# Attention into routed experts on one Trainium2 core: the last attention rows ahead of the last choices, fewer spare products, and the first expert rows loaded before the window tables, as two halves from two queues

## The chip, the cores and the metric

The kernel runs on one core of one Trainium2 chip. The metric is the device time of one launch in microseconds (us), the median of several runs; lower is better. The engines are called by the names of the profile: PE (TensorE), DVE (VectorE), ACT (ScalarE), POOL (GpSimd) and SP (SyncE), which only issues DMAs here.

## The reference

Three stages follow each other, all in float32.

```python
# 1. linear attention with decay: B=4, H=8, S=768, D=48
for t in range(S):
    y[:, :, t] = einsum(r[t], state + u * k[t] v[t])
    state = w * state + k[t] v[t]
x = y.transpose(0, 2, 1, 3).reshape(3072, 384)
# 2. one expert of 8 for each token, F1=1024
logits = x @ w_gate;  e_idx = argmax(logits);  gate_w = softmax(logits)[e_idx]
eom = sigmoid(x @ w_output_gate)
out[mask] = gate_w * eom[:, e] * (relu(x[mask] @ w1[e]) @ w2[e])
# 3. a gated layer over all tokens, F2=1536
return (silu(x @ w_gate) * (x @ w_val)) @ w_out
```

## The kernel before

**Attention.** The 768 positions are cut into 6 chunks of 128 (`CH`), and with 4 batches that makes 24 steps (`STEPS`), i = 0 to 23. A step's scores, its state and its output rows come from PE; POOL scales the keys, ACT copies and decays, DVE masks and adds. The last operation of a step is `attention_rows(i)` on DVE (L670), which waits for the step's last product (the semaphore `y_mm`, L1120) and writes `x_out`. After it PE turns the rows (`logits_turn`, L1057), ACT copies them to `a_xT` (L888), PE makes 16 logits for each token (`logits_mm`, L1065), and ACT copies those to `logits` (L892).

**Routing.** The steps form seven groups: five of 4 steps and, out of the last chunk, two of 2 steps (steps 20 and 21 are group 5, steps 22 and 23 group 6). Three DVE functions route a group: `choose(g)` (L705 to L722) finds each token's expert; `give_shares(g)` (L743 to L753) makes the factor of each row after ACT's two exponentials (L909, L910); `place(g)` (L729 to L737) reads from PE how many tokens with the same expert stand ahead (`ranks(g)`, three products, L1075 to L1077) and writes the row's place, `slot_i`. ACT then scales the rows (L915), and POOL scatters them to the table `x_sorted` in device memory (`store_rows`, L552, one indirect DMA for each step, on semaphore `x_stored`).

**Handover.** After group 6, PE adds up the counts of the experts (L1141), and DVE makes tables out of them (L777 to L820): which window of 416 rows belongs to which expert, where it starts and ends. The last of them sets `tables_made`. There are up to 16 windows. All engines read the number of windows out of a table (`last_window`, L335).

**Experts.** For each window SP loads 416 rows of `x_sorted` into `xg` (104 partitions, 4 rows in each, `load_rows`, L447; `xg_in` counts), PE turns them (`rows_turn`, L1154, 12 products), ACT and DVE split them in a high and a low part (L950, L825), and PE does `up` and `down` as three passes (L1145 to L1147) over 8 chunks of weights. Rows of window j+1 are turned while window j is computed, behind `up(j, 4)`, in PE's program order. Window 0 begins always at row 0. SP's queue at the handover is in this order:

```python
            sp.wait_ge(tables_made, 1)
            end = last_window(sp)
            ...
            sp.wait_ge(x_stored, 16 * STEPS)
            load_rows(0)
            put_tokens(0, 0)
            fill_behind(1)
```

`put_tokens` waits for the rows and writes their token numbers to memory (L453), `fill_behind` writes zeros behind the next expert's rows (L420), then come the first 4 chunks of the next expert's weights (L412, L415) and `next_rows(1)`, the load for window 1. POOL and ACT split the weights (L531, L897).

**Spare products.** `stay_warm(n, bank)` (L1025) makes PE multiply a unit matrix n times and throws the result away, so that the engine isn't idle. There are 8 of them ahead of `ranks(6)` (`WARM_RANKS`), 30 after the counts (`WARM_ROWS`) and 4 after the first rows are turned (`WARM_FIRST`). In the trace each stands as two matmuls.

The gated layer of stage 3 follows when the last window is done.

Of the kernel before, what the change touches and what calls it, by code (L numbers as in the profile page):

```python
# [48 lines left out]
def build(nc, r, k, v, w, u, w_gate, w_output_gate, w1, w2, w_ff_gate, w_ff_val, w_ff_out, out):  # L49
# [46 lines left out]
    with ExitStack() as ctx:  # L96
# [246 lines left out]
        def heads(t):  # L343
            return t.rearrange("p (h d) -> p h d", h=H)

        def x_rows(i):
            return x_out[:, i, :]

# [36 lines left out]
        PAIR_AT = (8, 9, 10)  # L385

        WARM_TABLES, WARM_ATTENTION = 7, 15
        WARM_RANKS, WARM_ROWS, WARM_FIRST = 8, 30, 4

        @block.sync  # L390
        def _(sp):
# [18 lines left out]
            def load_chunk(e, f):  # L410
                land = raw[:, f % RAW, :]
                sp.dma_start(land[:, 0:KC * P].rearrange("p (c f) -> p c f", c=KC),  # L412
                             w1[bass.ds(e, 1), :, f * P:(f + 1) * P].rearrange("o (c p) f -> p (o c) f", p=P)
                             ).then_inc(raw_in[f % RAW], 16)
                sp.dma_start(land[:, KC * P:WC],  # L415
                             w2[bass.ds(e, 1), f * P:(f + 1) * P, :].rearrange("o p n -> p (o n)")
                             ).then_inc(raw_in[f % RAW], 16)
# [10 lines left out]
            for c in range(1, CH):  # L428
                for b in range(B):
                    i = B * (c - 1) + b  # L430
                    sp.wait_ge(ruk_made, i + 1)
                    sp.wait_ge(bonus_done, i + 1)
                    sp.wait_ge(y_mm, i + 1)
                    load_qkv(c, b)
                    if c == 1 and b == 0:
                        fill(0)
                    if c == 2:
                        sp.wait_ge(w_split, b + 1)
                        load_chunk(0, RAW + b)
            sp.wait_ge(tables_made, 1)  # L440
            end = last_window(sp)

# [1 line left out]
                return sp.value_load(window_expert[0:1, bass.ds(j, 1)], min_val=0, max_val=E - 1)  # L444

            def load_rows(row):
                sp.dma_start(xg[0:WP, :, :], x_sorted[bass.ds(row, W), :].rearrange("(t p) n -> p t n", p=WP)  # L447
                             ).then_inc(xg_in, 16)

            def put_tokens(j, col):  # L450

                sp.wait_ge(xg_in, 16 * (j + 1))
                sp.dma_start(token_at[bass.ds(col, W), 0:1].rearrange("(t p) o -> p t o", p=WP),  # L453
                             xg[0:WP, :, ROW - 1:ROW].bitcast(I32),
                             allow_slow_non_contiguous=True).then_inc(tokens_put, 16)
# [12 lines left out]
                sp.wait_ge(tokens_put, put_due)  # L468
                load_rows(row)

            sp.wait_ge(x_stored, 16 * STEPS)
            load_rows(0)
            put_tokens(0, 0)
            fill_behind(1)
            e = expert_of(1)
# [119 lines left out]
        def _(dve):  # L595
# [78 lines left out]
            def done(ins):  # L674
                ins.then_inc(route_step, 1)
                steps[0] += 1
# [23 lines left out]
            def choose(g):  # L700

                first, n = GROUPS[g]
                gate_l = logits[:, first:first + n, 0:E]
                dve.wait_ge(logit_copied, first + n)
                done(dve.tensor_reduce(best[:, 0:n], gate_l, AX.X, ALU.max))  # L705
                settle()
                wait(dve, exps_made, 2 * g)
                dve.tensor_tensor(shifted[:, 0:n, :], gate_l, best[:, 0:n].unsqueeze(2).to_broadcast([P, n, E]),
                                  ALU.subtract).then_inc(shares_asked, 1)
                done(dve.tensor_tensor(is_best[:, 0:n, :], gate_l, best[:, 0:n].unsqueeze(2).to_broadcast([P, n, E]),  # L710
                                       ALU.is_equal))
                settle()
                done(dve.tensor_tensor(ranked[:, 0:n, :], is_best[:, 0:n, :],
                                       rank_w[:].unsqueeze(1).to_broadcast([P, n, E]), ALU.mult))
                settle()
                done(dve.tensor_reduce(best_rank[:, 0:n], ranked[:, 0:n, :], AX.X, ALU.max))
                settle()
                wait(dve, ranks_mm, g)
                done(dve.tensor_tensor(chosen_by[n][:], best_rank[:, 0:n].unsqueeze(1).to_broadcast([P, E, n]),
                                       rank_w[:].unsqueeze(2).to_broadcast([P, E, n]), ALU.is_equal))  # L720
                settle()
                dve.tensor_tensor_scan(flat(run_by[n][:]), flat(keep_by[n][:]), flat(chosen_by[n][:]), 0.0,  # L722
                                       ALU.mult, ALU.add).then_inc(chosen_made, 1)
# [32 lines left out]
            for i in range(STEPS):  # L756
                attention_step(i)
                if i == 0:
                    set_routing_up()
                for g, (first, n) in enumerate(GROUPS):  # L760
                    if i == first + n - 1 + RANK_AFTER:
                        give_shares(g)
                        place(g)
                if i == STEPS - 1:
                    choose(len(GROUPS) - 2)
                attention_rows(i)
                for g, (first, n) in enumerate(GROUPS[:CH - 1]):
                    if i == first + n - 1 + CHOOSE_AFTER:
                        choose(g)
            give_shares(len(GROUPS) - 2)  # L770
            place(len(GROUPS) - 2)
            choose(len(GROUPS) - 1)
# [1 line left out]
            place(len(GROUPS) - 1)  # L774

            dve.wait_ge(counts_mm, 1)
            done(dve.tensor_tensor(count[:], bank[6][:, 0:E], region_f[:], ALU.subtract))  # L777
            settle()
            done(dve.tensor_tensor(count_cmp[:], count[:].unsqueeze(2).to_broadcast([P, E, E]),
                                   edge_f[:].unsqueeze(1).to_broadcast([P, E, E]), ALU.is_gt))  # L780
# [99 lines left out]
        def _(act_e):  # L880
# [32 lines left out]
            def scale_rows(i):  # L913
                act_e.wait_ge(shares_made, group_of(i) + 1)
                act_e.activation(x_rows(i)[:, 0:DM], x_rows(i)[:, 0:DM], ACT.Copy,  # L915
                                 scale=share[:, i:i + 1]).then_inc(x_scaled, 1)
# [27 lines left out]
            first, n = GROUPS[-1]  # L944
            for i in range(first, first + n):
                scale_rows(i)

            def x_hi(j, c):
                act_e.wait_ge(xs_turned, KC * j + c + 1)
# [72 lines left out]
        def _(pe):  # L1022
# [109 lines left out]
                attention_step(i)  # L1132
            logits_mm(STEPS - 2)
            logits_turn(STEPS - 1)
            ranks(len(GROUPS) - 2)
            logits_mm(STEPS - 1)

            stay_warm(WARM_RANKS, bank[0])
            ranks(len(GROUPS) - 1)
            pe.wait_ge(ranks_read, len(GROUPS))  # L1140
            pe.matmul(bank[6][:, 0:E], ones[:], seen[:], start=True, stop=True).then_inc(counts_mm, 1)  # L1141
            stay_warm(WARM_ROWS, bank[0])

            def three_passes(ps, a_hi, a_lo, b_hi_, b_lo_, first, last):
# [3 lines left out]

            def rows_turn(j, c):
                if c == 0:  # L1150
                    pe.wait_ge(xg_in, 16 * (j + 1))
                wait(pe, x_lo_made, KC * (j - 1) + (c + 1))
                for t in range(WT):
                    mm = pe.transpose(bank[5 + c][:, t * WP:(t + 1) * WP], xg[0:WP, t, c * P:(c + 1) * P],  # L1154
                                      ident[0:WP, 0:WP])
                mm.then_inc(xs_turned, 1)
# [104 lines left out]
```

## Time and profile before

| | before |
|---|---|
| median of 3 runs | 880.84 us (879.64 to 881.88) |
| the profiled execution | 883.9 us, of which span 881.7 us |
| PE busy | 839.0 us, 95% of the span |
| DVE, ACT, POOL busy | 35%, 32%, 31% |
| mean granted clock of PE | 0.979 |

The span runs from the first to the last instruction; the time of the execution has 2.2 us around it. Busy time of PE is that of matmuls, which overlap. In the chain that ended last, PE has 86% of the span and DVE 7%.

### The profile page before, as it was taken

How to read it: one execution, taken by the hardware profiler on the slowest of the kernel's cores; microseconds unless marked ns; L12 is line 12 of the kernel's file. 1: busy time of each engine (PE TensorE's matmuls, PEld its weight loads, DVE VectorE, ACT ScalarE, POOL GpSimd, SP SyncE). 2: the span in 40 equal slices, each digit the busy share in tenths (PEclk: the TensorE clock that was granted, in tenths of full speed). 3: DMA queues.
4: the chain of work that ended last, by engine and by line, in shares of the span. 5: the costliest groups of instructions: out<-in, count | busy, mean ns of one | idle time of the engine just before them, and what ended most of it. 6: DMA issues, size and time to landing. Idle time of an engine off the chain costs nothing.

```text
span 881.7 us, 16027 instructions
## 1 busy us (share of the span) xinstructions
PE 839.0 (95%) x6056; PEld 763.5 (87%) x6056; DVE 313.0 (35%) x601; ACT 285.9 (32%) x559; POOL 275.5 (31%) x209
## 2 busy tenths in 40 slices
PE   7977998789999999999899999999999999999995
PEld 6876888789999999999788888888888888888885
DVE  6988878632222222221322222322322231222221
ACT  1634444313444444443433212221221222122111
POOL 5857867204555555546242100010010001001001
PEclk9998999779999999999999999999999999999999
DMA  9955564155665467545120000000000000000000
GB/s 186 188 127 137 111 135 101 55 130 149 173 161 144 131 179 177 142 124 163 54 55 0 24 14 1 1 36 0 0 36 0 0 0 36 0 0 36 0 1 37
DMA packets 138889, 67.05 MB, mean 76 GB/s; under 512 B 86232, under 2 KB 136536, under 8 KB 138840
## 3 DMA queue, kind: packets, MB, share of 16 engines
q1 hardware_dynamic: 135768, 56.91, 26.9%
q0 software_dynamic: 3072, 9.45, 2.9%
q8 instruction: 34, 0.56, 0.3%
q14 instruction: 15, 0.12, 0.0%
HBM read 51.76 MB, written 14.59 MB: 75 GB/s over the span
## 4 chain that ended last, share of the span: by engine, by line
PE 86%; DVE 7%; issue 2%; DMA 2%; SPq 1%; another core or an unknown queue 0%; POOL 0%; ACT 0%; POOLq 0%; DVEq 0%
PE bank L1145 25%; PE bank L1147 25%; PE bank L1146 25%; PE bank L1120 2%; PE bank L1099 2%; PE bank L1089 2%; DMA xg<-x_sorted 1%; PE bank L1038 1%; PE bank L1057 1%; PE bank L1043 1%; DVE attn L646 1%; PE bank L1112 1%; PE bank L1154 1%; PE bank L1025 1%; DVE rT L638 1%
## 5 line engine op out<-in xcount | busy, mean ns | idle before, releaser
L531 POOL TENSOR_TENSOR w_lo<-raw,w_hi 128x768 fp32r<-128x768 f32 x64 | 117.9, 1842 | 118.0 <-ACT w_hi L897 118.0
L865 DVE TENSOR_TENSOR act<-silu,bank 128x512 f32<-128x512 f32 x72 | 49.5, 688 | 287.4 <-PE bank L1147 276.7
L584 POOL DMA_INDIRECT out_dram<-o_out,sorted_token x24 | 23.5, 980 | 380.1 <-ACT o_out L1004 374.6
L1146 PE MATMUL bank<-bT,f_hi_late 128*128 (+1 forms) x288 | 112.8, 392 | 0.0
L1147 PE MATMUL bank<-bT,f_lo_late 128*128 (+1 forms) x288 | 112.8, 392 | 0.0
L1145 PE MATMUL bank<-bT,f_hi_late 128*128 (+1 forms) x288 | 112.1, 389 | 0.0
L996 ACT ACTIVATE silu<-bank 128x512 f32<-128x512 f32 x72 | 43.1, 598 | 175.6 <-PE bank L1147 175.6
L998 ACT CAST act_hi<-act 128x512 fp32r<-128x512 f32 x72 | 44.7, 621 | 157.4 <-DVE act L865 157.4
L830 DVE SCALAR_TENSOR_TENSOR h_lo<-bank,h_hi 128x416 fp32r<-128x416 f32 x64 | 37.9, 592 | 149.8 <-ACT h_hi L955 149.8
L955 ACT ACTIVATE h_hi<-bank 128x416 fp32r<-128x416 f32 x64 | 33.2, 518 | 128.2 <-PE bank L1147 128.2
L1145 PE MATMUL bank<-h_hi,w_hi 128*128 128x416 f32 x192 | 69.2, 360 | 0.0
L1145 PE MATMUL bank<-xT_hi,w_hi 128*128 (+1 forms) x192 | 67.6, 352 | 0.0
L1147 PE MATMUL bank<-xT_hi,w_lo 128*128 (+1 forms) x192 | 67.6, 352 | 0.0
L1146 PE MATMUL bank<-h_lo,w_hi 128*128 128x416 f32 x192 | 67.5, 352 | 0.0
L867 DVE TENSOR_TENSOR act_lo<-act,act_hi 128x512 fp32r<-128x512 f32 x72 | 49.9, 693 | 49.5 <-ACT act_hi L998 48.8
L1147 PE MATMUL bank<-h_hi,w_lo 128*128 128x416 f32 x192 | 67.3, 351 | 0.0
L1146 PE MATMUL bank<-xT_lo,w_hi 128*128 (+1 forms) x192 | 67.1, 349 | 0.0
L1145 PE MATMUL bank<-f_hi_late,act_hi 128*128 128x384 f32 x192 | 64.8, 337 | 0.1
L1147 PE MATMUL bank<-f_hi_late,act_lo 128*128 128x384 f32 x192 | 64.8, 337 | 0.0
L1146 PE MATMUL bank<-f_lo_late,act_hi 128*128 128x384 f32 x192 | 64.5, 336 | 0.0
L1147 PEld LDWEIGHTS bank<-bT,f_lo_late 128*128 128x128 f32 x288 | 54.0, 188 | 11.4
L1145 PEld LDWEIGHTS bank<-bT,f_hi_late 128*128 128x128 f32 x288 | 54.1, 188 | 10.1
(168 smaller groups left out, 1642.4 us busy)
## 6 DMA issues: line engine op xcount, KB each, us to landing
raw<-in_moe_w_dram SPq DMA_DIRECT2D x128, 192.0 KB, 3.5
x_sorted<-zeros SPq DMA_DIRECT2D x8, 625.6 KB
xg<-x_sorted SPq DMA_DIRECT2D x8, 625.6 KB
k_in<-in_k_dram SPq DMA_DIRECT2D x24, 192.0 KB
r_in<-in_r_dram SPq DMA_DIRECT2D x24, 192.0 KB
v_in<-in_v_dram SPq DMA_DIRECT2D x24, 192.0 KB
raw<-in_moe_w_gate_dram SPq DMA_DIRECT2D x12, 192.0 KB, 2.6
raw<-in_moe_w_val_dram SPq DMA_DIRECT2D x12, 192.0 KB, 2.8
```

The costliest lines, as they stand in the source:

```text
L531: pool.tensor_tensor(w_lo[:, f, :], raw[:, f % RAW, 0:WC], w_hi[:, f, :].bitcast(F32), ALU.subtract).then_inc(w_split, 1)
L584: pool.indirect_dma_start(out[:, :], bass.IndirectOffsetOnAxis(sorted_token[:, m * BT + t:m * BT + t + 1].bitcast(U32), 0), o_out[:, t, :] ...
L830: dve.scalar_tensor_tensor(h_lo[:, f % 4, :], bank[f % 2][:, 0:W], 0.0, h_hi[:, f % 4, :].bitcast(F32), ALU.max, ALU.subtract).then_inc(h_ ...
L865: dve.tensor_tensor(act[:, par, :], silu[:, par, :], bank[1][:], ALU.mult).then_inc(act_made, 1)
L867: dve.tensor_tensor(act_lo[:, par, :], act[:, par, :], act_hi[:, par, :].bitcast(F32), ALU.subtract).then_inc(act_lo_made, 1)
L955: act_e.activation(h_hi[:, f % 4, :], bank[f % 2][:, 0:W], ACT.Relu).then_inc(h_hi_made, 1)
L996: act_e.activation(silu[:, par, :], bank[0][:], ACT.Silu).then_inc(silu_made, 1)
L998: act_e.copy(act_hi[:, par, :], act[:, par, :]).then_inc(act_hi_made, 1)
L1089: mm = pe.matmul(bank[2 + half][:, q * P:(q + 1) * P], head_rows(kT, half, q), head_rows(rT, half, q), start=True, stop=True)
L1145: pe.matmul(ps, a_hi, b_hi_, start=first, stop=False)
L1146: pe.matmul(ps, a_hi, b_lo_, start=False, stop=False)
L1147: return pe.matmul(ps, a_lo, b_hi_, start=False, stop=last)
```

## The change

It has four parts. `attention_rows(23)` now stands ahead of `choose(5)` on DVE, and `logits_mm(23)` ahead of `ranks(5)` on PE. `WARM_RANKS` is 4 in place of 8. The load of window 0 no longer stands behind `tables_made` and `last_window` but ahead of them, and it is two DMAs of half the rows each, one from SP's queue and one from ACT's; the counts that wait for `xg_in` are raised by one load. The counts' product goes to bank 1 in place of bank 6.

```diff
+        def load_first_rows(eng, half):
+
+            at = slice(half * WT // 2, (half + 1) * WT // 2)
+            eng.dma_start(xg[0:WP, at, :], x_sorted[half * W // 2:(half + 1) * W // 2, :].rearrange("(t p) n -> p t n", p=WP)
+                          ).then_inc(xg_in, 16)
...
-        WARM_RANKS, WARM_ROWS, WARM_FIRST = 8, 30, 4
+        WARM_RANKS, WARM_ROWS, WARM_FIRST = 4, 30, 4
...
+            sp.wait_ge(x_stored, 16 * STEPS)
+            load_first_rows(sp, 0)
             sp.wait_ge(tables_made, 1)
             end = last_window(sp)
...
-                sp.wait_ge(xg_in, 16 * (j + 1))
+                sp.wait_ge(xg_in, 16 * (j + 2))
...
-            sp.wait_ge(x_stored, 16 * STEPS)
-            load_rows(0)
             put_tokens(0, 0)
...
-                if i == STEPS - 1:
-                    choose(len(GROUPS) - 2)
                 attention_rows(i)
                 for g, (first, n) in enumerate(GROUPS[:CH - 1]):
                     if i == first + n - 1 + CHOOSE_AFTER:
                         choose(g)
+            choose(len(GROUPS) - 2)
             give_shares(len(GROUPS) - 2)
...
             for i in range(first, first + n):
                 scale_rows(i)
+            act_e.wait_ge(x_stored, 16 * STEPS)
+            load_first_rows(act_e, 1)
...
             logits_turn(STEPS - 1)
+            logits_mm(STEPS - 1)
             ranks(len(GROUPS) - 2)
-            logits_mm(STEPS - 1)
-
             stay_warm(WARM_RANKS, bank[0])
...
-                    pe.wait_ge(xg_in, 16 * (j + 1))
+                    pe.wait_ge(xg_in, 16 * (j + 2))
```

On DVE, at the end of attention, before (`best` to `run` is `choose(5)`, `x_out` is the row operation of step 23, `open_terms` begins `give_shares(5)`):

```order
L654 TENSOR_TENSOR cv<-v_in,ruk_sum 128x384
L705 TENSOR_REDUCE best<-logits 128x2
L708 TENSOR_TENSOR shifted<-logits,best 128x16
L710 TENSOR_TENSOR is_best<-logits,best 128x16
L713 TENSOR_TENSOR ranked<-is_best,rank_w 128x16
L716 TENSOR_REDUCE best_rank<-ranked 128x2
L719 TENSOR_TENSOR chosen_86<-best_rank,rank_w 128x16
L722 SCALAR_TENSOR_TENSOR run_98<-keep_100,chosen_86 128x16
L670 TENSOR_TENSOR x_out<-bank,cv 128x384
L743 TENSOR_TENSOR open_terms<-open_exp,chosen_86 128x16
```

The same place on DVE in the changed kernel:

```order
L661 TENSOR_TENSOR cv<-v_in,ruk_sum 128x384
L677 TENSOR_TENSOR x_out<-bank,cv 128x384
L712 TENSOR_REDUCE best<-logits 128x2
L715 TENSOR_TENSOR shifted<-logits,best 128x16
L717 TENSOR_TENSOR is_best<-logits,best 128x16
L720 TENSOR_TENSOR ranked<-is_best,rank_w 128x16
L723 TENSOR_REDUCE best_rank<-ranked 128x2
L726 TENSOR_TENSOR chosen_86<-best_rank,rank_w 128x16
L729 SCALAR_TENSOR_TENSOR run_98<-keep_100,chosen_86 128x16
L750 TENSOR_TENSOR open_terms<-open_exp,chosen_86 128x16
```

The seven instructions of `choose(5)` have moved behind the row operation.

On PE from the last attention product to the first rows of the experts, before (`x_out` is `logits_turn`, `router` is `logits_mm`, `chosen`, `run` and `seen` are `ranks`, the operand `ident` alone is a spare product, `seen` alone with 128x8 is the counts):

```order
L1120 MATMUL bank<-v_in,attn 64x48 x16
L1065 MATMUL bank<-router,a_xT 32x16 x12
L1057 MATMUL bank<-ident,x_out 128x128 x3
L1075 MATMUL bank<-chosen_86,not_before 128x16
L1076 MATMUL bank<-run_98,ones 128x16
L1077 MATMUL bank<-seen,ones 128x16
L1065 MATMUL bank<-router,a_xT 32x16 x12
L1025 MATMUL bank<-ident 128x128 x8
L1075 MATMUL bank<-chosen_86,not_before 128x16
```

And in the changed kernel:

```order
L1128 MATMUL bank<-v_in,attn 64x48 x16
L1073 MATMUL bank<-router,a_xT 32x16 x12
L1065 MATMUL bank<-ident,x_out 128x128 x3
L1073 MATMUL bank<-router,a_xT 32x16 x12
L1083 MATMUL bank<-chosen_86,not_before 128x16
L1084 MATMUL bank<-run_98,ones 128x16
L1085 MATMUL bank<-seen,ones 128x16
L1033 MATMUL bank<-ident 128x128 x4
L1083 MATMUL bank<-chosen_86,not_before 128x16
```

The last logits have passed the ranks of group 5, and 4 spare products are gone.

On SP behind the last loads of attention, before (`token_at` is `put_tokens`):

```order
L399 DMA v_in<-in_v_dram 128x8x48
L335 TENSOR_LOAD windows_over
L335 ISA x2
L447 DMA xg<-x_sorted 104x4x385
L453 DMA token_at<-xg 104x4x1
```

And in the changed kernel:

```order
L405 DMA v_in<-in_v_dram 128x8x48
L349 DMA xg<-x_sorted 104x2x385
L335 TENSOR_LOAD windows_over
L335 ISA x2
L462 DMA token_at<-xg 104x4x1
```

The load has passed the read of the table and has half its size; the other half stands on ACT, behind its last scaled rows.

## Rows read from the trace of the kernel before

**Rows 1.** The page, busy time of the engines

```profile
PE 839.0 (95%) x6056; PEld 763.5 (87%) x6056; DVE 313.0 (35%) x601; ACT 285.9 (32%) x559; POOL 275.5 (31%) x209
```

**Rows 2.** Windows: stretch and its length, busy us (instructions) of each engine, clock, DMA share, GB/s

```profile
161.00:168.00 7.00, 2.94 (x63) 2.36 (x63) 3.00 (x11) 1.60 (x5) 3.95 (x4) 0.76 0.31 115
...
176.00:182.00 6.00, 6.00 (x31) 6.00 (x31) 5.34 (x27) 0.00 (x0) 1.96 (x2) 0.52 0.18 68
182.00:188.40 6.40, 3.62 (x33) 3.42 (x31) 0.00 (x0) 0.00 (x0) 0.00 (x0) 1.00 0.45 100
188.40:192.00 3.60, 3.57 (x20) 3.57 (x21) 1.59 (x3) 1.52 (x3) 0.00 (x0) 0.53 0.36 70
192.00:419.00 227.00, 226.28 (x1238) 221.98 (x1237) 54.47 (x92) 93.99 (x161) 114.09 (x60) 1.00 0.58 157
```

**Rows 3.** Timeline at the end of attention: start, us, engine, line, operation, idle before

```profile
161.57 1.14 PE L1120 MATMUL bank<-v_in,attn 128*64 128x48 f32 x32
...
163.46 0.19 DVE L722 TENSOR_TENSOR_SCAN run<-keep,chosen 128x16 f32<-128x16 f32 x1
...
165.29 0.98 POOL L552 DMA_INDIRECT x_sorted<-x_out,slot_i  x1 [0.30 <-issue]
167.20 0.56 DVE L670 TENSOR_TENSOR x_out<-bank,cv 128x384 f32<-128x384 f32 x1 [3.55 <-remote]
```

**Rows 4.** Timeline of the last two groups' routing

```profile
168.75 0.48 ACT L888 COPY a_xT<-bank 128x384 f32<-128x384 f32 x1 [1.15 <-PE bank L1057]
...
169.74 0.52 PE L1065 MATMUL bank<-router,a_xT 128*32 128x16 f32 x24
...
170.19 3.78 PE L1025 MATMUL bank<-ident 128*128 128x128 f32 x16
...
170.80 0.16 DVE L705 TENSOR_REDUCE best<-logits 128x2 f32<-128x16 f32 x1
...
171.92 0.23 DVE L722 TENSOR_TENSOR_SCAN run<-keep,chosen 128x16 f32<-128x16 f32 x1
...
173.56 0.55 PEld L1075 LDWEIGHTS bank<-chosen,not_before 128*128 128x128 f32 x2
...
174.48 0.59 PE L1077 MATMUL bank<-seen,ones 128*128 128x16 f32 x2
...
175.52 0.17 DVE L737 CAST slot_i<-slot_f 128x2 int32<-128x2 f32 x1
```

**Rows 5.** Timeline: the last scatter and the last table

```profile
177.77 0.98 POOL L552 DMA_INDIRECT x_sorted<-x_out,slot_i  x1 [0.30 <-issue]
...
181.79 0.17 DVE L820 TENSOR_TENSOR window_col<-rows_before,offset 128x16 int32<-128x16 f32 x1
```

**Rows 6.** Windows around the load of window 0, columns as in rows 2

```profile
179.00:180.00 1.00, 1.00 (x6) 1.00 (x6) 0.90 (x4) 0.00 (x0) 0.00 (x0) 0.50 0.52 197
180.00:182.00 2.00, 2.00 (x13) 2.00 (x12) 1.76 (x11) 0.00 (x0) 0.00 (x0) 0.56 0.00 0
...
183.40:185.00 1.60, 1.60 (x16) 1.60 (x16) 0.00 (x0) 0.00 (x0) 0.00 (x0) 1.00 0.54 92
185.00:187.00 2.00, 0.62 (x6) 0.42 (x4) 0.00 (x0) 0.00 (x0) 0.00 (x0) 1.00 0.87 223
```

**Rows 7.** The chain that ended last: start, us, what (windows 0 and 1)

```profile
182.78 5.60 DMA xg<-x_sorted
...
197.92 6.94 DMA xg<-x_sorted
```

**Rows 8.** Timeline of PE: rows of window 0, spare products, rows of window 1

```profile
188.43 2.22 PE L1154 MATMUL bank<-ident,xg 104*128 104x104 f32 x12 [2.81 <-DMA xg<-x_sorted]
190.45 1.83 PE L1025 MATMUL bank<-ident 128*128 128x128 f32 x8
...
204.91 0.58 PE L1154 MATMUL bank<-ident,xg 104*128 104x104 f32 x4 [0.72 <-DMA xg<-x_sorted]
```

**Rows 9.** Window around the passage from the experts to the gated layer

```profile
417.30:424.00 6.70, 4.36 (x21) 3.58 (x20) 2.49 (x4) 2.83 (x6) 0.00 (x0) 1.00 0.15 44
```

More of the change, by code:

```diff
@@ L776, in _ @@
             dve.wait_ge(counts_mm, 1)
-            done(dve.tensor_tensor(count[:], bank[6][:, 0:E], region_f[:], ALU.subtract))
+            done(dve.tensor_tensor(count[:], bank[1][:, 0:E], region_f[:], ALU.subtract))
             settle()
@@ L1140, in _ @@
             pe.wait_ge(ranks_read, len(GROUPS))
-            pe.matmul(bank[6][:, 0:E], ones[:], seen[:], start=True, stop=True).then_inc(counts_mm, 1)
+            pe.matmul(bank[1][:, 0:E], ones[:], seen[:], start=True, stop=True).then_inc(counts_mm, 1)
             stay_warm(WARM_ROWS, bank[0])
```

## The prediction

> **What bounds the kernel now.** I read the page first: PE is busy for 95% of the span [rows 1], so time can only be won where PE waits, or where it runs at the lower of its two clock levels. A table of windows over the program shows where: from 192 to 419 PE is busy 226.28 of 227 us at full clock, but the handover around 161 to 192 is thin [rows 2]. The timeline of that stretch has the reasons, in four pieces.
>
> First, the last product of attention is over at 161.57 + 1.14 = 162.7, and DVE finishes `choose(5)` at 163.65, yet the row operation of step 23, which needs nothing else, starts only at 167.20, with 3.55 us of idle time put down to "remote", that is, to nothing the profile can name [rows 3]. POOL's scatters run through this time [rows 3]. Behind it the clock is at 1.2 GHz: 0.52 in 176 to 182 [rows 2].
>
> Second comes the routing of the last two groups. `choose(6)` is over at 171.92 + 0.23 = 172.15, but the ranks of group 6 begin at 173.56, since 16 spare matmuls stand in front of them from 170.19 [rows 4].
>
> Third, the load. The last scatter is issued at 177.77, and the last table is made at 181.96 [rows 5]. The load of window 0 is issued at 182.78 and has landed 5.60 us later, at 188.38 [rows 7]. The scatters' data are long there: the DMA share is 0.52 in 179 to 180 and 0.00 after 180 [rows 6].
>
> Fourth, PE waits 2.81 us for the rows and begins at 188.43, at half clock (0.53 up to 192) [rows 8, 2]. At 204.91 it waits once more, 0.72 us, for the rows of window 1, whose load was issued at 197.92 and took 6.94 us [rows 7, 8]. From there on the expert stage has no gap worth the name [rows 2].
>
> So the gate for the whole rest is the landing of window 1's rows. Its issue comes out of SP's queue, which is one chain from the landing of window 0: tokens, zeros, four chunks of weights, next rows. From 188.38 to 204.86 that is 16.5 us [rows 7], and no part of it is changed. Whatever window 0's rows gain, the end gains, as long as PE is at the gate in time.
>
> **The change part by part.** Order and spare products. I take it that the stall up to 167.20 stays, since neither the products nor the scatters ahead of it move. DVE then does the rows from 167.20 to 167.76 and `choose(5)` after them, 1.35 us by `choose(6)` (170.80 to 172.15 [rows 4]): done at 169.1. That was free before, under the stall. The last logits go when `a_xT` is copied, at 169.23 [rows 4], and take 0.45 (169.74 to 170.19 [rows 4]); so `ranks(5)` begins at 169.7 in place of just ahead of 169.74. A `ranks` takes 1.51 (173.56 to 175.07 [rows 4]): 171.2. `place(5)` follows, 0.5 by the way from 175.07 to `slot_i` at 175.52 [rows 4], then `choose(6)`, 1.35: 173.1. The 8 spare matmuls left take half of 3.37 (170.19 to 173.56), so PE is free at 172.9 and no longer the one that is late. `ranks(6)` ends at 173.1 + 1.5 = 174.6 in place of 175.07. Gain: 0.45 us. So the order alone costs about 1 us on this path when the stall is there, and the spare products give back 1.4. If the stall were not there, the rows would be out at 163.3 and the order would gain some 0.5; both ways the sum is about 0.5. Bounds: 0 to 0.8.
>
> The load ahead of the tables. Everything from `slot_i` moves with the 0.45. What the load waits for now is the last scatter's count. Its data end at 180.0 at the latest [rows 6]. From data to count I take the load of rows itself: 92 GB/s for 1.6 us and 223 for 2 us [rows 6] make 593 KB by 187.0 of 641 KB (416 rows of 385 floats), so its data end near 187.3 and its count is full 1.1 later, at 188.38. The scatter's data may end some tenths ahead of 180.0, so I put its count at 180.6, with bounds of 180.0 and 181.1. The issue then is at 180.65 in place of 182.78: gain 2.1, bounds 1.6 and 2.7. Queued behind it on SP is only the read of the table (tables made at 181.96, under the load's flight), and on ACT the splitting of the rows that it loads; neither is late.
>
> The halves. The trace has no load from two queues, so I bound it. In the load's first 1.6 us of data the share is only 0.54, at 92 GB/s; in the next 2 us it is 0.87 at 223 GB/s [rows 6], so there the DMA engines themselves are nearly full. Two queues can only help the first part. If it went at 223 as well, 147 KB would take 0.66 in place of 1.6: at most 0.9 gained. From below: no gain, or a loss of 0.3 if the second issue or the mixing costs. It is nearest to no change for the larger part of the bytes; I take 0.4. The Trainium skill ("DMA: Bandwidth & Descriptors", section "Issuing engines are not separate DMA queues") says that DMAs from several issuing engines share the same 16 DMA engines and save only issue time. By that rule this term would be 0; the row with 0.87 agrees with it, the one with 0.54 leaves room.
>
> PE at the gate. The 60 spare matmuls of `WARM_ROWS` end in before at 188.43 - 2.81 = 185.6 [rows 8]. They start 0.45 earlier now, and the rows are there at 188.4 - 3.0 = 185.4, so the 2.81 us of waiting is nearly gone and the clock shouldn't fall ahead of the turning. Then turning (2.22) and spare matmuls (1.83) run at 2.4 GHz and take about half [rows 8]: the first expert product begins some 1.4 us sooner after the landing. None of that reaches the end: PE only waits longer at the gate, 0.72 + 1.4 = 2.1 us.
>
> Sum: 0.45 + 2.1 + 0.4 = 2.95, say 3.0 us. Of the profiled execution (883.9, span 881.7) that leaves 880.9, span 878.7. The profiled execution is 3.1 above the median of 880.84; the same gain on the median gives **877.8**.
>
> **The rivals.** 0.3% is 2.6 us here, about what a measurement of this kernel can tell from no change.
>
> The load gains only in part (0.25). The halves share the engines and gain nothing, or the scatters' count comes later than I take it, or the routing part is zero: 0.45 + 2.1 = 2.55, or down to 1.5. Time 878.3 to 879.3. For it speaks the 0.87; against it that one such miss alone still leaves 2.5.
>
> The wait at the gate costs the clock (0.08). PE has fallen to half clock after waiting 2.81 us [rows 8, 2]; through the 2.34 us or so of idle in 417.3 to 424 (4.36 busy of 6.70) it kept 1.00 [rows 9]. My 2.1 is on the safe side, but close. A fall would last about the 3.6 us of 188.4 to 192 and cost half of that, 1.8, right on the path: gain 1.2, time 879.6.
>
> The stall goes away (0.04). If the 3.55 us are bound up with DVE's order, the routing comes that much sooner: 877.8 - 3.5 = 874.3. Nothing ties it to DVE, and POOL's scatters stay.
>
> Slower (0.03). With 8 spare matmuls fewer PE does less ahead of the experts, and the low clock, which lasted from the stall up to about 182 in before [rows 2], lasts into them. Each us of expert products at half clock costs 0.5; at 6 us all of the 3.0 is eaten, and a spell like that of before (some 14 us from the stall's end) costs 7: 884.8. Against it: the 60 spare matmuls of `WARM_ROWS` remain and the clock came back during them.
>
> The forecast itself, a gain of 2.5 to 3.6, has 0.60.
>
> **How the numbers follow.** Faster by over 0.3%: nearly all of the forecast's case (0.56), the stall gone (0.04), and a little of the partial case (0.02): 0.62. Within 0.3%: 0.35. Slower: 0.03. The forecast's own range is 877.2 to 878.4. To hold the time 8 times in 10, the range leaves out the stall's end and the slower case and takes in most of the partial case and the scatter of the runs: 876.7 to 879.8.
>
> **What the profile after would show.** The row operation of step 23 still near 167; `ranks(6)` starting right behind `choose(6)`; two loads of `xg` issued within 0.1 us of each other about 2.5 us before they were, ahead of the last table; their landing near 185.4; PE turning at full clock; a wait of about 2 us at the rows of window 1, some 3 us earlier than 204.91; all after it shifted alike. I am wrong if the landing moves by less than 2 us, if PE's clock is low between 195 and 205, or if PE doesn't wait at window 1's rows, for then the gate isn't the one I named.

## The result, and the profile after

| | before | after |
|---|---|---|
| median of 20 runs each | 879.63 us (876.30 to 881.88) | 876.02 us (872.80 to 881.11) |
| ratio to before, 95% interval | | 0.9963 (0.9949 to 0.9977) |
| profiled execution, its span | 883.9, 881.7 | 876.19, 874.2 |

The kernel became 3.3 us faster by the ratio (2.0 to 4.5), and 3.6 by the medians; 3.0 was forecast. The time of 876.02 lies 1.8 below the 877.8 forecast, and 0.7 below the low end of its range. Two more things in the table matter. The median of 20 runs of before is 1.2 below the 880.84 of three runs from which the forecast started. And the profiled execution of before, 883.9, lies above every one of its 20 runs.

The page of the changed kernel, span and PE's line (busy, share, instructions):

```profile
span 874.2 us, 16013 instructions
...
PE 837.4 (96%) x6048; PEld 760.5 (87%) x6048; DVE 312.7 (36%) x601; ACT 285.4 (33%) x559; POOL 274.7 (31%) x209
```

Its windows, with columns as in [rows 2] (stretch, length, busy us of PE, weight load, DVE, ACT, POOL, then clock, DMA share, GB/s):

```profile
161.00:168.00 7.00, 5.18 (x106) 4.41 (x104) 5.97 (x32) 3.73 (x12) 4.82 (x5) 0.96 0.31 115
168.00:174.00 6.00, 5.66 (x27) 5.55 (x27) 4.66 (x25) 1.12 (x2) 3.03 (x4) 0.50 0.38 136
174.00:179.00 5.00, 4.82 (x42) 4.62 (x41) 1.64 (x10) 0.00 (x0) 0.00 (x0) 0.97 0.44 128
179.00:182.00 3.00, 2.80 (x23) 2.64 (x24) 1.34 (x3) 1.32 (x3) 0.00 (x0) 1.00 0.29 50
182.00:410.00 228.00, 225.77 (x1235) 221.38 (x1233) 54.70 (x93) 94.06 (x161) 113.92 (x60) 1.00 0.58 156
```

In these windows PE's low clock lies at 168 to 174, ahead of the rows, with an edge on each side (0.96 and 0.97); when window 0 is turned, from 179, it is 1.00, where [rows 2] had 0.53. The timeline of the same stretch, from attention's last product to the rows of window 1:

```profile
161.50 1.14 PE L1128 MATMUL bank<-v_in,attn 128*64 128x48 f32 x32
162.69 0.56 DVE L677 TENSOR_TENSOR x_out<-bank,cv 128x384 f32<-128x384 f32 x1 [0.33 <-PE bank L1128]
...
167.22 0.19 DVE L729 TENSOR_TENSOR_SCAN run<-keep,chosen 128x16 f32<-128x16 f32 x1
167.46 0.61 PE L1083 MATMUL bank<-chosen,not_before 128*128 128x16 f32 x2 [0.90 <-DVE run L729]
...
171.62 0.98 POOL L559 DMA_INDIRECT x_sorted<-x_out,slot_i  x1 [0.31 <-issue]
174.29 0.34 SPq L349 DMA_DIRECT2D xg<-x_sorted  x1
174.30 0.67 ACTq L349 DMA_DIRECT2D xg<-x_sorted  x1
...
175.64 0.17 DVE L826 TENSOR_TENSOR window_col<-rows_before,offset 128x16 int32<-128x16 f32 x1
179.07 1.29 PE L1161 MATMUL bank<-ident,xg 104*128 104x104 f32 x12 [0.26 <-DMA xg<-x_sorted]
180.20 1.08 PE L1033 MATMUL bank<-ident 128*128 128x128 f32 x8
195.76 0.58 PE L1161 MATMUL bank<-ident,xg 104*128 104x104 f32 x4 [2.21 <-DMA xg<-x_sorted]
```

And the chain that ended last, from the row operation of step 22 to the two loads of rows:

```profile
159.50 0.57 DVE x_out L677
...
174.30 4.73 DMA xg<-x_sorted
...
188.50 7.21 DMA xg<-x_sorted
```

Set beside [rows 3 to 8]: the row operation of step 23 starts 0.05 after PE's last product (162.64) and not 3.5 us late. The ranks of group 6 follow `choose(6)` by 0.05 us (167.22 + 0.19 to 167.46). Both halves are issued within 0.01 us, ahead of the last table, and land after 4.73 us in place of 5.60. In this profile the wait ahead of window 0 has shrunk from 2.81 to 0.26 us (1.40 in a second profile of the same kernel, below), and the one ahead of window 1 has grown from 0.72 to 2.21.

Between the two profiles window 1's rows come 204.86 - 195.71 = 9.15 us earlier, far more than the runs gained. To separate the change from what is special to the one profile of before, I use one ruler below: the time from DVE's row operation of step 22 to each event. After, it starts at 159.50. In the kernel before it starts at 159.57, and the chain names the stall, 3.9 us later, thus:

```profile
159.57 0.57 DVE x_out L670
...
163.49 3.68 another core or an unknown queue
```

To the issue of window 0's load the ruler gives 182.78 - 159.57 = 23.2 us before and 14.8 after. The table has it for every profile of this study (us; the first three columns from the row operation of step 22; "w0 to w1" is from PE's start on window 0's rows to its start on window 1's):

| profile, one execution each | step 23's rows | first issue | landing | wait w0 | wait w1 | w0 to w1 |
|---|---|---|---|---|---|---|
| before | 7.6 | 23.2 | 28.8 | 2.81 | 0.72 | 16.5 |
| order alone | 3.2 | 17.4 | 23.3 | 5.69 | 1.44 | 17.1 |
| spare products alone | 4.0 | 18.0 | 23.8 | 3.25 | none | 16.9 |
| early load alone | 4.0 | 15.6 | 21.2 | 3.49 | none | 16.7 |
| late halves alone | 4.0 | 16.1 | 21.2 | 2.36 | 0.49 | 16.2 |
| before, window 1's rows first | 4.0 | 16.9 | 22.6 | 3.74 | none | 16.7 |
| **after** | 3.2 | 14.8 | 19.5 | 0.26 | 2.21 | 16.7 |
| after, again | 3.2 | 14.6 | 19.3 | 1.40 | 2.40 | 16.9 |
| after, one whole load | 3.2 | 14.9 | 20.5 | 2.06 | 2.72 | 17.2 |
| after, halves in one queue | 3.2 | 14.8 | 20.0 | 0.73 | 2.27 | 16.8 |
| after, 8 spare products | 3.2 | 14.5 | 19.2 | 2.89 | 1.96 | 16.4 |
| after, window 1's rows first | 3.2 | 14.9 | 19.5 | 1.01 | none | 14.3 |
| the same, spare products behind | 3.2 | 14.9 | 19.4 | none | none | 14.3 |

Where the low clock lies moves these numbers as well. Without the stall and with the load left late, SP's issue is at 16.9 in the two profiles whose clock is full until the tables (late halves alone, where ACT's is at 16.1, and window 1's rows first), and at 17.4 and 18.0 in the two whose clock is low over part of the routing.

### The profile page after: what moved, and what is told of

It is laid out like the page before. It is cut to its first block, busy times and chain, and to the rows that moved or that the text cites. A ratio compares the mean times of both kernels' runs of the same rounds, so it can differ in the third digit from the quotient of the medians.

```text
span 874.2 us, 16013 instructions
## 1 busy us (share of the span) xinstructions
PE 837.4 (96%) x6048; PEld 760.5 (87%) x6048; DVE 312.7 (36%) x601; ACT 285.4 (33%) x559; POOL 274.7 (31%) x209
## 4 chain that ended last, share of the span: by engine, by line
PE 84%; DVE 5%; DMA 2%; issue 1%; SPq 1%; POOL 0%; ACT 0%; POOLq 0%; DVEq 0%
PE bank L1152 25%; PE bank L1154 25%; PE bank L1153 25%; PE bank L1107 2%; PE bank L1128 2%; DMA xg<-x_sorted 1%; PE bank L1097 1%; PE bank L1161 1%; PE bank L1065 1%; PE bank L1051 1%; PE bank L1046 1%; PE bank L1120 1%; DVE attn L653 1%; DVE shifted L715 0%; DVE ranked L720 0%
```

## The experiments

All are timed by their ratio to runs of before on the same chip, with a 95% interval. One percent is 8.8 us, so an interval of plus or minus 0.0016 is 1.4 us: as wide as most parts of the change. A gain in us below is the ratio's, at 880 us. Where the parts are sized, the profiles do it, with one execution each.

### The four parts, each alone on the kernel before

**The order alone**, with the counts in bank 1:

```
-                if i == STEPS - 1:
-                    choose(len(GROUPS) - 2)
                 attention_rows(i)
...
+            choose(len(GROUPS) - 2)
...
-            ranks(len(GROUPS) - 2)
             logits_mm(STEPS - 1)
+            ranks(len(GROUPS) - 2)
```

> The kernel before with the new order alone: the last attention rows ahead of choose(5) on DVE, the last logits ahead of ranks(5) on PE. Theory A (the late row operation of step 23 belongs to an execution, not to DVE's order): the profile may or may not show it; where it shows it, the order costs up to 1 us, else it gains 0 to 0.6 us. Median within 1 us of before. Theory B (the order takes the stall away): the row operation starts near 162.7 and the median is 2.5 to 5 us lower.

Measured: 878.21 us, ratio 0.9977 (0.9961 to 0.9993), a gain of 2.0 us (0.6 to 3.4). That lies between the two theories, above 0 to 0.6 and below 2.5 to 5. Its timeline (the row operation of step 23, `choose(6)`, the ranks of group 6):

```profile
164.04 0.56 DVE L670 TENSOR_TENSOR x_out<-bank,cv 128x384 f32<-128x384 f32 x1 [0.33 <-PE bank L1119]
...
168.56 0.19 DVE L722 TENSOR_TENSOR_SCAN run<-keep,chosen 128x16 f32<-128x16 f32 x1
170.13 0.42 PE L1074 MATMUL bank<-chosen,not_before 128*128 128x16 f32 x2
```

The stall isn't there: the rows wait 0.33 us, for PE. The ranks start 170.13 - 168.75 = 1.4 us after `choose(6)`, since 16 spare matmuls still stand in front. The first issue is at 17.4 on the ruler, between the 16.9 and 18.0 of profiles with the old order, so this profile doesn't show where a gain of 2.0 would come from.

**The spare products alone:**

```
-        WARM_RANKS, WARM_ROWS, WARM_FIRST = 8, 30, 4
+        WARM_RANKS, WARM_ROWS, WARM_FIRST = 4, 30, 4
```

> The kernel before with 4 in place of 8 spare products ahead of ranks(6). ranks(6) then starts right behind choose(6). If PE is at half clock there, it gains 1.4 us (172.15 in place of 173.56); at full clock the 8 products take half as long and are over before choose(6), and it gains 0. Median 0 to 1.4 us lower. Theory B has nothing to add: the stall stays as it was.

Measured: 880.56 us, ratio 1.0006 (0.9989 to 1.0022): nothing. This is before's own order on DVE and PE, and yet the stall is missing:

```profile
164.83 0.54 DVE L670 TENSOR_TENSOR x_out<-bank,cv 128x384 f32<-128x384 f32 x1
```

In the table this row is at 4.0 us in all profiles with the old order but that of before, and at 3.2 in all with the new. So the old order alone doesn't make the stall: 1 of 13 profiles has it, and 4 of the 5 with the old order don't. Whether the old order makes it possible now and then isn't shown, as none in 8 profiles with the new order against 1 in 5 can be chance. The order takes off 4.0 - 3.2 = 0.8 us at this row.

**The load ahead of the tables, whole and from SP:**

```
+            sp.wait_ge(x_stored, 16 * STEPS)
+            sp.dma_start(xg[0:WP, :, :], x_sorted[0:W, :]...).then_inc(xg_in, 16)
             sp.wait_ge(tables_made, 1)
...
-            sp.wait_ge(x_stored, 16 * STEPS)
-            load_rows(0)
```

> The kernel before with the load of window 0 ahead of the tables, whole, on SP (the counts' product in bank 1, as in the changed kernel). By the sum of the prediction the issue comes 2.1 us sooner against the last slot, and the median falls by 2.1 us (1.6 to 2.7). The rival that the gate lies elsewhere: 0 to 1 us.

Measured: 878.93 us, ratio 0.9989 (0.9973 to 1.0005), a gain of 1.0 us (-0.4 to 2.4), which doesn't rule out the 2.1. The last scatter, the chain and PE's rows:

```profile
175.30 0.98 POOL L553 DMA_INDIRECT x_sorted<-x_out,slot_i  x1 [0.30 <-issue]
...
177.93 5.65 DMA xg<-x_sorted
...
183.62 2.34 PE L1155 MATMUL bank<-ident,xg 104*128 104x104 f32 x12 [3.49 <-DMA xg<-x_sorted]
```

The issue comes at 15.6 us on the ruler, in place of 16.9 where the load stays late (before with window 1's rows first, which changes nothing up to there): 1.3 sooner. But the two executions differ ahead of the load. Here the clock was at half over part of the routing, and the last scatter is issued at 12.96 on the ruler; there it was at full up to the tables, and the scatter is issued at 12.45. Counted from its own last scatter, the load is issued after 177.93 - 175.30 = 2.6 us in place of 178.03 - 173.57 = 4.5:

```profile
173.57 1.06 POOL L552 DMA_INDIRECT x_sorted<-x_out,slot_i  x1 [0.30 <-issue]
178.03 0.37 SPq L447 DMA_DIRECT2D xg<-x_sorted  x1
```

So the part itself gains 1.8 here. PE is free earlier than the rows, waits 3.49 us, and its clock then is 0.55 from 182 to 189.6. It comes to window 1's rows 16.7 us after its start on window 0 and doesn't wait there at all.

**The halves alone, behind the tables:**

```
-            load_rows(0)
+            load_first_rows(sp, 0)
...
+            act_e.wait_ge(tables_made, 1)
+            act_e.wait_ge(x_stored, 16 * STEPS)
+            load_first_rows(act_e, 1)
```

The counts that wait for `xg_in` are raised by one load, as in the change.

> The kernel before with the load of window 0 where it was, behind the tables, but as two halves from SP and ACT. By the prediction the landing takes 5.2 us in place of 5.60 (4.7 to 5.9) and the median falls by 0.4 us. If the halves share the engines and nothing is gained, 5.6 us and no difference. From the profile after, whose landing took under 4.8 us, I now expect the lower end, 4.7.

Measured: 877.41 us, ratio 0.9972 (0.9954 to 0.9990). From SP's issue to the landing:

```profile
179.78 4.26 DMA xg<-x_sorted
```

ACT, which reads no table ahead of it, issued its half 0.8 us ahead of SP's, at 178.99; the landing comes at 21.2 in place of 22.6 on the ruler, 1.4 sooner. The gain of 2.5 by the ratio is more than that, and more than the 0.4 expected; the interval begins at 0.9.

The four ratios add up to a gain of 4.9 us with some 3 us of uncertainty, against 3.3 for the whole: they neither contradict the sum nor size a part.

### The halves, taken off the changed kernel

**One whole load in place of the halves:**

```
-            load_first_rows(sp, 0)
+            sp.dma_start(xg[0:WP, :, :], x_sorted[0:W, :]...).then_inc(xg_in, 16)
...
-            act_e.wait_ge(x_stored, 16 * STEPS)
-            load_first_rows(act_e, 1)
```

The counts that wait for `xg_in` are lowered by one load again.

> The changed kernel with the load of window 0 as one DMA of all rows from SP, still ahead of the tables. If the halves are worth what the profiles show (landing 4.73 and 4.26 us with halves against 5.6 to 5.9 whole), its landing takes 5.6 to 5.9 us and it is 1.0 to 1.2 us slower than the changed kernel, a gain of about 2.3 us on the kernel before. If the halves are worth only the 0.4 of the prediction: 0.4 slower.

Measured: 878.07 us, ratio 0.9982 (0.9967 to 0.9998): a gain of 1.6 us, 1.7 less than the changed kernel's, though the intervals overlap. The chain, PE at window 1's rows, and the window behind:

```profile
177.10 5.64 DMA xg<-x_sorted
...
199.98 0.95 PE L1160 MATMUL bank<-ident,xg 104*128 104x104 f32 x4 [2.72 <-DMA xg<-x_sorted]
...
197.20:206.00 8.80, 6.08 (x21) 5.77 (x21) 0.59 (x1) 1.24 (x2) 1.80 (x1) 0.61 0.53 163
```

The load takes 5.64 us whole against 4.73 in halves: 0.9. Here the wait of 2.72 us at the gate also cost the clock (0.61 in 197.2 to 206), which the forecast had as a rival. From window 1's rows to the gated layer it takes 219.3 us in this profile and 216.5 in all where the clock stays: 2.8 lost.

**Both halves from SP's queue:**

```
             load_first_rows(sp, 0)
+            load_first_rows(sp, 1)
...
-            act_e.wait_ge(x_stored, 16 * STEPS)
-            load_first_rows(act_e, 1)
```

> The changed kernel with both halves issued by SP, one behind the other, ACT issuing none. If it is the second queue that shortens the landing, it takes 5.6 us or more as the whole load does. If it is the smaller DMAs, it takes 4.7 us as in the changed kernel, the second one issued 0.4 us later: about 5.0.

Measured: 877.34 us, ratio 0.9984 (0.9966 to 1.0002). SP's issues, and the chain, which follows the second:

```profile
174.41 0.80 SPq L349 DMA_DIRECT2D xg<-x_sorted  x2
...
174.80 4.79 DMA xg<-x_sorted
```

From the first issue to the landing: 179.59 - 174.41 = 5.2 us. With 5.64 for one whole load and 4.73 for two queues, about half comes from cutting the load in two and half from the second queue. The times of this and of the whole load don't tell that apart; the landings do, though this one stands in a single profile.

### The gate

**Window 1's rows ahead of four chunks of weights**, in the changed kernel:

```
             put_tokens(0, 0)
             fill_behind(1)
+            next_rows(1)
             e = expert_of(1)
...
-            next_rows(1)
```

> The changed kernel with the load of window 1's rows ahead of the first four chunks of the next expert's weights in SP's queue. If the landing of window 1's rows is the gate, PE's wait of 2.21 us at them is gone and the median is 1.5 to 2.2 us lower than that of the changed kernel. If PE or the weights are the gate instead, there is no gain, and if the weights come too late PE waits for w_split at window 1: slower by up to 4 us.

Measured: 875.14 us, ratio 0.9937 (0.9914 to 0.9960). PE on the rows of window 0 and window 1:

```profile
181.32 1.29 PE L1161 MATMUL bank<-ident,xg 104*128 104x104 f32 x12 [1.01 <-DMA xg<-x_sorted]
...
195.64 0.52 PE L1161 MATMUL bank<-ident,xg 104*128 104x104 f32 x4
```

The wait at window 1's rows is gone, and PE goes from one to the other in 14.32 us in place of 16.69. The rest of the expert stage behind takes its 216.5 us as before. So the gate is the one that I named, and in the changed kernel the place of this load in SP's queue holds it.

**The same in the kernel before:** the same two lines moved.

> The kernel before with the load of window 1's rows ahead of the first four chunks of weights, and nothing else of the change. In the kernel before PE waits 0 to 1.4 us at these rows, since its clock is low behind the wait for window 0; so with the wait gone the gain is 0.3 to 1.0 us. If the rows were the gate to the full height in the kernel before too: 2.3 us.

Measured: 881.14 us, ratio 1.0017 (0.9998 to 1.0036): no gain, where 0.3 to 1.0 us was expected, and perhaps a loss. Nothing on record shows where a loss would come from.

```profile
183.73 2.34 PE L1154 MATMUL bank<-ident,xg 104*128 104x104 f32 x12 [3.74 <-DMA xg<-x_sorted]
...
200.45 0.52 PE L1154 MATMUL bank<-ident,xg 104*128 104x104 f32 x4
...
182.00:189.60 7.60, 5.87 (x26) 5.79 (x27) 1.59 (x3) 1.52 (x3) 0.00 (x0) 0.55 0.43 97
```

Here too no wait is left at window 1's rows, but from 183.73 to 200.45 it is still 16.7 us. Behind the 3.74 us of waiting the clock is 0.55 from 182 to 189.6, and the slow PE is just as late as the transfer was. The kernel before had two gates of nearly one length, PE at half clock and the load. The change takes the first away, as PE keeps its clock: with new order and early load the clock is full at window 0's rows in all seven profiles, behind waits of 0 to 2.89 us, and in the six others it is at half behind waits of 2.36 to 5.69. The two sets of waits overlap, so a shorter wait alone isn't shown to be the cause.

### Spare products again, and the changed kernel again

**Eight spare products in the changed kernel:** `WARM_RANKS` 4 to 8.

> The changed kernel with 8 spare products ahead of ranks(6) again. At full clock 8 of them take 2.0 us behind ranks(5) and end when choose(6) ends: no difference, or 0 to 0.4 us slower. If the clock is low there they take 3.4 us and delay ranks(6) by 1.2 us. Median 0 to 0.6 us slower than the changed kernel.

Measured: 875.34 us, ratio 0.9953 (0.9934 to 0.9973). `choose(6)` and the ranks of group 6:

```profile
165.20 2.03 PE L1033 MATMUL bank<-ident 128*128 128x128 f32 x16
166.99 0.19 DVE L729 TENSOR_TENSOR_SCAN run<-keep,chosen 128x16 f32<-128x16 f32 x1
167.24 0.40 PE L1083 MATMUL bank<-chosen,not_before 128*128 128x16 f32 x2
```

The ranks still follow at once, since at full clock 16 spare matmuls take 2.03 us and end at 167.23. Only at half clock, as in [rows 4] and in the order-alone profile, are they in the way. Here `ranks` takes 0.40 at its first line, where the changed kernel's 0.61 at 167.46 shows its clock falling. The new order gives the ground for fewer spare products, and they aren't worth anything that the runs can tell. In this profile the clock stays full through the whole handover, which it does in none of the twelve others; one execution doesn't show that the eight products did it.

**The changed kernel again**, unedited, with other runs of before:

> The changed kernel itself once more. If the late row operation of step 23 belongs to single executions and not to the old order, it is absent here as in most profiles, or present by chance; the row operation then follows the last product within 0.4 us. Ratio to the kernel before 0.996 (0.995 to 0.998); landing of window 0's halves 4.6 to 4.8 us; a wait of 2.0 to 2.7 us at window 1's rows.

Measured: 876.52 us (12 runs, 873.95 to 880.48), ratio 0.9967 (0.9951 to 0.9983): the result stands. Its profiled execution was the slowest of the 12, 4.3 us above the changed kernel's first profile. Of these, 1.8 are a later row operation of step 22 (161.27 in place of 159.50), 1.0 lies outside the span, and 1.6 stand here:

```profile
197.47 0.84 PE L1161 MATMUL bank<-ident,xg 104*128 104x104 f32 x4 [2.40 <-DMA xg<-x_sorted]
...
197.40:201.20 3.80, 3.73 (x14) 3.60 (x15) 0.00 (x0) 0.00 (x0) 0.82 (x1) 0.55 0.66 206
```

Behind a wait of 2.40 us the clock is 0.55 for 3.8 us, and from here to the gated layer it takes 218.1 us in place of 216.5.

### The best version

**Window 1's rows first, and 18 spare matmuls behind the experts.** In the changed kernel's profile PE waits 2.34 us ahead of the gated layer, and then its clock falls:

```profile
412.32 0.47 PE L1152 MATMUL bank<-bT,f_hi_early 128*128 128x512 f32 x1 [2.34 <-DVE bT L861]
...
413.20:416.60 3.40, 3.40 (x10) 2.63 (x9) 0.18 (x1) 0.77 (x1) 0.00 (x0) 0.50 0.00 0
```

From there to the end of the span it takes 461.9 us, in place of 460.3 in the profiles where the clock stays: about 1.55 us. The edit, on the kernel with window 1's rows first:

```
             for f in range(FC1 - 2, FC1):
                 down(end, f).then_inc(down_mm, 1)
+            stay_warm(9, bank[0])
```

> The changed kernel with window 1's rows ahead of the weights, and 9 spare products on PE behind the last product of the experts, where PE idles 2.34 us ahead of the gated layer. In three of the profiles so far the clock falls just behind this gap and the first 5.4 us up to the next gap take 6.9; with the gap filled it never falls there. Gain of 0 to 1.5 us on the kernel without these products, 0.7 on the median. If the products delay the layer instead: 0.2 slower.

Measured: 873.86 us, ratio 0.9942 (0.9923 to 0.9962); its profiled execution was the fastest of 8, 868.75.

```profile
403.95 2.17 PE L1033 MATMUL bank<-ident 128*128 128x128 f32 x18
406.45 0.47 PE L1152 MATMUL bank<-bT,f_hi_early 128*128 128x512 f32 x1 [0.33 <-DVE bT L861]
...
403.90:412.00 8.10, 6.83 (x39) 5.55 (x38) 3.17 (x5) 4.11 (x7) 0.00 (x0) 1.00 0.00 0
```

The wait is down to 0.33 and the clock stays at 1.00. The 0.7 expected of the spare products isn't seen: the interval doesn't tell this kernel from window 1's rows first alone (0.9937), which had kept its clock at this place in its profile without help. Both have medians below the changed kernel's and ratios below its 0.9963, by 1.8 to 2.3 us. Their intervals overlap with its own, so that they beat before is measured (by 5 us), and that they beat the changed kernel rests on the removed wait of 2.2 us as well.

## Why the prediction was wrong, and where it was right

Two terms made the forecast time too high: the level from which the gain was taken off, and the halves. The mechanism of the gate was right, and the gain of 3.3 to 3.6 us lies in the 2.5 to 3.6 forecast.

**The level was off: the step that put the time outside the range.** The step "the same gain on the median gives 877.8" took 880.84 from three runs. Twenty give 879.63, so the same 3.0 us end at 876.6. That is 1.2 of the 1.8 us by which I missed. The later medians of before, 879.81 to 880.00 of 25 to 35 runs, say the same, and the changed kernel came to 876.52 in its second set. The range had room for the scatter of the gain, none for that of the start: its low end stood 1.1 under the forecast, and an error of the start alone was 1.2.

**The size of the halves was off.** "I take 0.4", with 0.9 as the bound for the first part of the load going at full rate. Measured: 5.60 to 5.91 us whole, in six profiles, and 4.5 to 4.7 in halves issued together, in five: 1.0, above the bound. The 0.6 that this is more than forecast is as much as the rest of the miss, but the interval of the gain (2.0 to 4.5) is too wide to put one down to the other. Choosing a value near nothing, "nearest to no change for the larger part of the bytes", had no row behind it; the 0.54 share at the load's start [rows 6] was the row that bore on it. The Trainium skill says that several issuing engines only save issue time ("DMA: Bandwidth & Descriptors", section "Issuing engines are not separate DMA queues"). For the second queue the runs nearly agree: it gave 0.5 us (5.2 to 4.7), about the time of one issue more on SP (174.41 to 174.80, 0.39). But two transfers in one queue had already gained 0.4 over one, and of that the page's section says nothing.

**Order and load were about right.** For the load 2.1 was forecast (1.6 to 2.7), worked out as an issue 2.9 us behind the last scatter in place of 5.0. The eight profiles with the early load have 2.6 to 2.8, and the five with the late one 4.5 to 5.0 (SP's issue): 1.7 to 2.4 gained. For order and spare products 0.45 was forecast. Where the clock is full up to the ranks of group 6, the last scatter is issued at 12.45 us on the ruler with the old order and at 11.77 with the new:

```profile
171.05 0.98 POOL L559 DMA_INDIRECT x_sorted<-x_out,slot_i  x1 [0.31 <-issue]
173.81 0.34 SPq L349 DMA_DIRECT2D xg<-x_sorted  x1
```

This is the changed kernel with 8 spare products, from a row operation at 159.28; the second profile of the changed kernel has 11.77 too, with 4. So the order gives 0.7 there, and the spare products nothing. Where the clock is low over part of the routing, it is 12.1 with the whole change, against 12.9 to 13.0 with one part of it. Against 22.6 for the landing in before without the stall, the changed kernel with its halves in two queues has 19.2 to 19.5: 3.1 to 3.4, for a forecast of 3.0. That base is one profile; the order alone and the spare products alone, with a lower clock over the routing, have 23.3 and 23.8.

**"I take it that the stall up to 167.20 stays" was wrong.** It isn't in the kernel before as a rule. The clue was on the table: that execution took 3.1 us more than the median and more than each run listed. The rival "the stall goes away" was wrong in its cause too, as far as the runs go, since four of five profiles with the old order have no stall: had I read the row as one execution's accident, the working of the order would have started from rows at 163.3, and come to the same half microsecond, as the step itself says. That a wrong premise did no harm to the sum was luck. Of the 8.4 us between the two profiles at the issue (23.2 to 14.8), 3.6 are the stall (7.63 to 4.0), 2.1 the change (16.9 to 14.8), and what is left, 2.7, is put down to the low clock that lay over the routing behind the stall [rows 2, 4]; this last is a remainder, not measured by itself. The spare products alone, with the old order, no stall and a low clock there, have 18.0 in place of 16.9.

**The gate was right.** The wait at window 1's rows was to be 2.1 and is 2.21, and 2.40 in the second profile. The first expert product was to begin 1.4 us sooner after the landing and does by 1.3 (192.03 - 188.38 = 3.65 before, 181.40 - 179.03 = 2.37 after). At window 0's rows the wait was to be "nearly gone", and is 0.26 at full clock; but in the second profile of the same kernel it is 1.40, at full clock too, so the 0.26 was in part luck. With window 1's rows issued first it vanishes and the time falls again. What I had not seen is that "as long as PE is at the gate in time" was a close thing: in the kernel before PE at half clock takes as long as the transfer. With the early load alone it lands sooner, PE waits, the clock drops, and PE then comes to window 1's rows without waiting. The load for them was issued at 193.13 and takes 6.7 to 7.7 us where its landing shows, so PE at 200.29 was late by less than half a microsecond. From window 0's rows to window 1's it takes 16.2 to 17.1 us in the six profiles where PE starts there at half clock: in three of them PE waits at the end (0.49 to 1.44), in three it doesn't. In the changed kernel's two profiles it takes 16.7 and 16.9, and PE waits in both. That the two gates are alike, so that the end gained what the landing gained, is luck: the forecast took SP's queue for the only one.

**The wait at the gate costing the clock (0.08) was too small a chance.** Of the five profiles with that wait at some 2 to 2.7 us, three kept the clock (1.96, 2.21, 2.27) and two didn't (2.40, 2.72), at a cost of 1.6 and 2.8. I had taken the 2.34 us gap of [rows 9] as proof that such a wait is safe. That very gap cost the clock, at 1.4 to 1.6 us, in 7 of the 12 profiles that have it, the changed kernel's own among them. One row at full clock shows what can happen, not what must.

**Slower (0.03)** rested on low clock reaching into the experts through fewer spare products. It is 0.50 in 168 to 174 and 1.00 from 179 to 410, and eight or four products make no difference that the times can tell.

## What to carry to other kernels

Before a profile's rows become terms, set its execution's time beside all the runs: one that lies above them all may have something in it that the kernel doesn't have as a rule, and an idle time that the profile can't name is the first suspect. Three runs are too few for the level when the range is only 3 us wide. When two profiles are compared, look where the clock is low in each, and count from the nearest event in the same profile; otherwise a clock that fell at another place is taken for the change. Try a load on the path as two halves from two queues (1.0 us here), and the load behind it ahead of what isn't needed as soon (2.2 us of waiting here). When a wait for data is removed, ask what the clock did after it: PE at half clock can be a second gate behind the first, nearly as long.

## What the runs showed of the hardware

- A DVE row operation stood still for 3.55 us, with nothing in the trace to release it, in 1 of 13 profiles [rows 3]. POOL's scatters run there in all of them. The cause stays open, and so does whether it needs the old order.
- 641 KB in rows of 1,540 bytes from DRAM: 5.60 to 5.91 us from issue to landing as one transfer (six profiles), 5.2 from the first issue as two in one queue (one profile), 4.5 to 4.7 as two in two queues (five).
- The length of a wait alone doesn't decide what TensorE's clock does after it. Ahead of window 0's rows it was at half after 2.36 and 2.81 us, and at full (1.29 us for 12 products in place of 2.34) after 2.89. At window 1's rows it stayed after 1.96 to 2.27 and fell after 2.40 and 2.72, and behind the same 2.34 us gap ahead of the gated layer it stayed in 5 profiles and fell in 7.
- The row operation of step 22 starts anywhere between 156.2 and 162.9 us in 13 profiles, ahead of all that was edited. It is a difference as large as that between most single runs of one kernel (872.80 to 881.11 after); the fastest execution (868.75, span 866.8) has the 156.2.
